# Block transposes on VectorE, x^T through a scratch, and up blocks in six equal pairs

### Which function is being tuned?

```python
w = exp(weight_gen - max(weight_gen, -1)); w = w / (sum(w, -1) + 1e-9)
x_pad = concatenate([zeros((B, 6, D)), x], axis=1)
x_unf = x_pad[:, arange(S)[:, None] + arange(7)[None, :]].reshape(B, S, 7, 8, 24)
a = einsum('bshk,bskhg->bshg', w, x_unf).reshape(B * S, D)
g = a @ w_gate
out = (g * (1 / (1 + exp(-g))) * (a @ w_val)) @ w_out
```

### What does the change do?

The last step of the convolution writes its sum in blocks of 32 columns. From group 2 on, VectorE transposes the 32x32 blocks of it in one instruction (slot 6), ScalarE copies the result to a high part and VectorE subtracts (slot 7). Eight DMAs put both parts into a scratch in HBM in the order of x^T, and ten fetch `xt`, `swap` and `tail` of both parts, each half of the rows where it is needed. The columns of x^T stand in another order, so each output store becomes four DMAs. TensorE transposes for groups 0 and 1 alone, and the PSUM banks alternate without a break. The runs of down products stand behind up blocks 1, 3, 5, 7, 9 and 11, and one run each stands behind the first pass of up blocks 2 and 4.

```diff
@@ -65,30 +65,33 @@
 CONV_OF_FIRST = [0, 2, 2, 1, 2, 2, 1, 1, 1, 0, 0, 0]
 CONV_OF_SECOND = [2, 2, 2, 2, 2, 2, 1, 0, 0, 0, 0, 0]
 AHEAD_SLOT = 9
-XT_SLOT = 8
-FIRST_XT_SLOT = 9
+PE_GROUPS = 2
+PE_XT_SLOT = 9
+TURN_SLOT, SPLIT_SLOT = 6, 7
+LATE_RUN_SLOTS = (2, 4)
 RUNS_IN_SLOT = [
     (),
-    (((-4, 1), (-3, 0)), ((-3, 1), (-2, 0)), ((-2, 1), (-1, 0)), ((-1, 1),)),
-    (),
+    (((-3, 1), (-2, 0)), ((-2, 1), (-1, 0))),
+    (((-1, 1),),),
     (((0, 0),),),
     (((0, 1), (1, 0)),),
-    (),
     (((1, 1), (2, 0)), ((2, 1), (3, 0))),
     (),
-    (((3, 1), (4, 0)), ((4, 1), (5, 0)), ((5, 1),)),
-    (((6, 0),),),
+    (((3, 1), (4, 0)), ((4, 1), (5, 0))),
     (),
-    (((6, 1), (7, 0)), ((7, 1), (8, 0))),
+    (((5, 1), (6, 0)), ((6, 1), (7, 0))),
+    (),
+    (((7, 1), (8, 0)), ((8, 1), (9, 0))),
 ]
 RUNS_OF_FIRST = RUNS_IN_SLOT[:5] + [
     (((1, 1), (2, 0)),),
...
@@ -174,8 +185,12 @@
         prod = [sb(f"prod{i}", [P, GX]) for i in range(2)]
         attn = sb("attn", [P, GX])
-        attn_main = sb("attn_main", [P, GT, P])
-        attn_tail = sb("attn_tail", [P, GT * TAIL])
+        attn_parts = sb("attn_parts", [P, GX])
+        attn_main = attn_parts[:, 0:GT * P].rearrange("p (t c) -> p t c", t=GT)
+        attn_tail = attn_parts[:, GT * P:GX]
+        attn_blocks = attn_parts[:].rearrange("p (b t c) -> p t b c", b=CBLOCKS, t=GT)
         xt_hi = [sb(f"xt_hi{i}", [P, GCOLS], F32R) for i in range(2)]
...
@@ -191,6 +206,13 @@
         hid_lo = [sb(f"hid_lo{i}", [P, GCOLS], F32R) for i in range(RING)]
         out_half = sb("out_half", [P, GX])
         out_sb = [sb(f"out_sb{i}", [P, GX]) for i in range(2)]
+        turned = sb("turned", [P, GX], F32R)
+        turned_hi = sb("turned_hi", [P, GX], F32R)
+        flipped = [[nc.dram_tensor(f"flipped_{part}{i}", (D, GCOLS), F32) for part in ("hi", "lo")]
+                   for i in range(2)]
         ps = ctx.enter_context(nc.psum_tensor("ps", [P, 8 * 512], F32))
         gate_ps = [ps[:, i * 512:(i + 1) * 512] for i in (0, 2)]
...
@@ -391,29 +407,60 @@
                              x_own[0:1, 0:SLAB - back * D]).then_inc(slab_loaded[par], 16)
             def store(g, par, shift=FIRST_GROUP):
                 sp.wait_ge(out_copied, g + 1)
-                sp.dma_start(out_own[:, bass.ds((g + shift) * GX, GX)], out_sb[par][:]).then_inc(out_free[par], 16)
+                for t in range(GT):
+                    rows = slice(t * BLOCK, (t + 1) * BLOCK)
+                    sp.dma_start(out_quarters[:, :, bass.ds((g + shift) * GX + t * D, D)],
+                                 out_sb[par][rows, :].rearrange("p (r d) -> p r d", d=D)).then_inc(
+                        out_free[par], 16)
+            def flip(g, par, turn):
+                for h, (ready, src) in enumerate(((turned_high, turned_hi), (turned_low, turned))):
+                    sp.wait_ge(ready, g - PE_GROUPS + 1)
+                    dst = flipped[par][h][:, :].rearrange("(b i) (r e) -> r i b e", i=BLOCK, r=QUARTERS)
+                    for r in range(QUARTERS):
+                        rows = slice(r * BLOCK, (r + 1) * BLOCK)
+                        sp.dma_start(dst[r], src[rows, :].bitcast(F32).rearrange(
+                            "p (b e) -> p b e", b=CBLOCKS)).then_inc(put[par][h], 16)
+                for h, (x_t, swap, tail) in enumerate(((xt_hi, swap_hi, tail_hi), (xt_lo, swap_lo, tail_lo))):
+                    sp.wait_ge(put[par][h], 16 * PUTS * (turn + 1))
+                    src = flipped[par][h]
+                    for dst, rows in ((x_t[par][:], slice(0, P)), (swap[par][LOWER, :], UPPER),
+                                      (swap[par][UPPER, :], LOWER), (tail[par][LOWER, :], slice(P, D)),
+                                      (tail[par][UPPER, :], slice(P, D))):
+                        sp.dma_start(dst.bitcast(F32), src[rows, :]).then_inc(got[par][h], 16)
             load_slab(2, 0)
-            with sp.Fori(1, (NG - 4) // 2) as it:
-                load_slab(2 * it + 1, 1)
-                store(2 * it - 2, 0)
-                load_slab(2 * it + 2, 0)
-                store(2 * it - 1, 1)
-            load_slab(NG - 3, 1)
-            store(NG - 6, 0)
-            load_last(NG - 2, 0)
-            store(NG - 5, 1)
-            load_last(NG - 1, 1)
-            for g in range(NG - 4, NG - 1):
+            load_slab(3, 1)
+            with sp.Fori(0, (NG - 6) // 2) as it:
+                store(2 * it, 0)
+                flip(2 * it + 2, 0, it)
+                load_slab(2 * it + 4, 0)
+                store(2 * it + 1, 1)
+                flip(2 * it + 3, 1, it)
+                load_slab(2 * it + 5, 1)
+            for n in range(NG - 5, NG):
+                g = n - 1
                 store(g, g % 2, FIRST_GROUP if g + FIRST_GROUP < NG else FIRST_GROUP - NG)
-            last = out_own[:, (FIRST_GROUP - 1) * GX:FIRST_GROUP * GX].rearrange("p (l h d) -> p h l d", l=2, h=2)
+                if n + 1 < NG:
+                    flip(n + 1, (n + 1) % 2, (n + 1) // 2 - 1)
+                if NG - 2 <= n + 3 < NG:
...
@@ -437,34 +484,39 @@
         @block.tensor
         def _(pe):
-            def transposes(g, par):
-                b = xt_bank(g, par)
+            def transposes(g):
+                b = 1 - g
                 for i in range(GT + GT // 2):
-                    src = attn_main[:, i, :] if i < GT else attn_tail[:, (i - GT) * P:(i - GT + 1) * P]
+                    if i < GT:
+                        src, at, tiles, t = attn_main[:, i, :], 0, GT, i
+                    else:
+                        src, at, tiles, t = attn_tail[:, (i - GT) * P:(i - GT + 1) * P], GT * HALF, GT // 2, i - GT
                     for rows, dst in ((LOWER, gate_ps[b]), (UPPER, value_ps[b])):
-                        last = nc.tensor.transpose(dst[:, i * HALF:(i + 1) * HALF], src[rows, :],
-                                                   ident[rows, rows])
+                        dst = dst[:, at:at + tiles * HALF].rearrange("p (q t c) -> p t q c", q=2, c=BLOCK)
+                        last = nc.tensor.transpose(dst[:, t], src[rows, :], ident[rows, rows])
                 last.then_inc(xt_ready, 1)
-            def up(n, j, par, first, final=False):
+            def up(n, j, par, first, behind_first_pass=()):
                 if j == 0 and first:
                     pe.wait_ge(xt_hi_done, 1)
+                elif j == 0 and n < PE_GROUPS:
+                    pe.wait_ge(x_twin, 4 * n + 2)
                 elif j == 0:
-                    pe.wait_ge(x_twin, 4 * n + 2)
+                    pe.wait_ge(got[par][0], 16 * GETS * (n // 2))
                 if first and j * P % WCOLS == 0:
                     c = j * P // WCOLS
                     if c > 0:
                         pe.wait_ge(weights_lo, c)
-                q, b = slot(n, j), bank(n, par, j, final)
-                if j == xt_slot(n) + 1 and not final:
+                q, b = slot(n, j), bank(n, j)
+                if first and j == PE_XT_SLOT + 1:
                     pe.wait_ge(hid_done, q)
-                elif j == xt_slot(n) + 2 and not final:
-                    pe.wait_ge(xt_split, 2 * n + 4)
+                elif first and j == PE_XT_SLOT + 2:
+                    pe.wait_ge(xt_split, 4)
                 elif first and j == 1:
                     pe.wait_ge(xt_split, 2)
                 elif j > 0 or not first:
...
@@ -484,6 +536,8 @@
                     pe.wait_ge(first_lo, len(DIFF_BANKS))
                 both(up_hi[:, 0, :], xt_hi[par], start=True)
+                for run in behind_first_pass:
+                    down(run)
                 both(up_lo[:, 0, :], xt_hi[par])
                 if opening:
                     pe.wait_ge(first_swap, SWAPS // 2)
...
@@ -495,6 +549,8 @@
                 both(up_lo[:, 2, :], tail_hi[par])
                 if opening:
                     pe.wait_ge(xt_split, 1)
+                elif j == 0 and n >= PE_GROUPS:
+                    pe.wait_ge(got[par][1], 16 * GETS * (n // 2))
                 both(up_hi[:, 0, :], xt_lo[par])
                 if opening:
...
@@ -560,20 +616,25 @@
                 n, j, half, _ = run[-1]
                 taken["ended"] = half * (slot(n, j) + 1)
-            def group(n, par, first=False, final=False):
+            def group(n, par, first=False):
                 for j in range(MT):
-                    up(n, j, par, first, final)
-                    runs = (RUNS_OF_FIRST if first else RUNS_IN_SLOT)[j]
+                    runs = []
+                    for run in (RUNS_OF_FIRST if first else RUNS_OF_LAST if n == NG - 1 else RUNS_IN_SLOT)[j]:
+                        if run[0][0] >= 0:
+                            runs.append([(n, k, half, first) for k, half in run])
+                        elif not first:
+                            runs.append([(n - 1, MT + k, half, False) for k, half in run])
+                    if j in LATE_RUN_SLOTS:
+                        up(n, j, par, first, runs)
+                        continue
```

(105 more changed lines are left out.)

### What did one profiled run look like?

The page is one execution under the profiler, slowest core; times in us unless marked ns, Lnnn a source line. Parts: engine busy times, 40 slices in busy tenths (PEclk is TensorE's granted clock), DMA queues, the critical chain, the costliest instruction groups (busy, mean ns, idle before and its releaser), DMA issues.

```text
span 1267.0 us, 32607 instructions
## 1 busy us (share of the span) xinstructions
PE 1251.3 (99%) x13467; PEld 1104.9 (87%) x13467; DVE 978.8 (77%) x1410; ACT 655.8 (52%) x1133; POOL 6.6 (1%) x14
## 2 busy tenths in 40 slices
PE   6999999999999999999999999999999999999998
PEld 4888888888888888888888888888888888888887
DVE  8998878778877778777788777887778877777743
ACT  6554565545655446555465554555555555544553
POOL 0000000000000000000000000000000000100000
PEclk9999999999999999999999999999999999999999
DMA  9111100111011111001110111100111101110000
GB/s 307 47 45 45 37 22 33 45 45 46 14 41 37 45 46 34 24 33 45 45 45 14 38 40 45 45 25 33 33 45 45 45 14 38 39 45 14 14 14 14
DMA packets 13953, 53.31 MB, mean 42 GB/s; under 512 B 1392, under 2 KB 5232, under 8 KB 13680
## 3 DMA queue, kind: packets, MB, share of 16 engines
q1 hardware_dynamic: 13808, 51.25, 11.8%
HBM read 38.66 MB, written 12.58 MB: 40 GB/s over the span
## 4 chain that ended last, share of the span: by engine, by line
PE 98%; DVE 2%; DMA 0%; ACT 0%; issue 0%; DVEq 0%; ACTq 0%
PE ps L476 61%; PE ps L530 35%; PE ps L477 1%; PE ps L447 1%; DVE prod L769 0%; DVE attn L774 0%; DMA probs<-in_weight_gen 0%; PE ps L585 0%; DVE up_lo L847 0%; DVE probs L903 0%; DVE stat L901 0%; DVE attn L769 0%; DVE attn_main L780 0%; DVE hid_lo L805 0%; DVE out_sb L820 0%
## 5 line engine op out<-in xcount | busy, mean ns | idle before, releaser
L690 ACT ACTIVATE silu<-ps 128x512 f32<-128x512 f32 x384 | 230.1, 599 | 462.9 <-PE ps L476 461.3
L530 PE MATMUL ps<-down_w,hid_hi 64*128 64x384 f32 x3072 | 458.3, 356 | 0.0
L863 DVE TENSOR_TENSOR hid<-ps,silu 128x512 f32<-128x512 f32 x384 | 264.2, 688 | 198.9 <-PE ps L477 98.1
L530 PE MATMUL ps<-down_w,hid_lo 64*128 64x192 f32 x3072 | 389.9, 250 | 0.0
L530 PEld LDWEIGHTS ps<-down_w,hid_lo 64*128 64x128 f32 x3072 | 293.1, 187 | 10.7
L530 PEld LDWEIGHTS ps<-down_w,hid_hi 64*128 64x128 f32 x3072 | 288.4, 184 | 8.8
L805 DVE TENSOR_TENSOR hid_lo<-hid,hid_hi 128x512 fp32r<-128x512 f32 x384 | 262.3, 683 | 9.9 <-ACT hid_hi L665 9.9
L665 ACT CAST hid_hi<-hid 128x512 fp32r<-128x512 f32 x384 | 235.9, 614 | 28.1 <-PE ps L530 28.0
L769 DVE TENSOR_TENSOR prod<-slab,probs 128x768 f32<-128x768 f32 x192 | 182.8, 953 | 3.7
L774 DVE TENSOR_TENSOR attn<-attn,prod 128x768 f32<-128x768 f32 x160 | 152.3, 952 | 0.0
L476 PE MATMUL ps<-xt_hi,up_hi 64*128 64x512 f32 x384 | 150.5, 392 | 0.7 <-DVE up_lo L847 0.7
(11 more groups left out here) (92 smaller groups left out, 2654.9 us busy)
## 6 DMA issues: line engine op xcount, KB each, us to landing
slab<-in_x SPq DMA_DIRECT2D x29, 960.0 KB
out<-out_sb SPq DMA_DIRECT2D x31, 384.0 KB, 2.3
probs<-in_weight_gen SPq DMA_DIRECT2D x1, 2912.0 KB, 16.9
slab<-in_x SPq DMA_DIRECT2D x2, 840.0 KB
up_raw<-in_moe_w_gate SPq DMA_DIRECT2D x4, 288.0 KB, 9.7
down_raw<-in_moe_w_out SPq DMA_DIRECT2D x2, 576.0 KB, 7.1
up_raw<-in_moe_w_val SPq DMA_DIRECT2D x4, 192.0 KB, 10.3
slab<-in_x SPq DMA_DIRECT2D x2, 288.0 KB, 4.3
```

The costliest lines, as they stand in the source:

```text
L530: last = nc.tensor.matmul(down_ps[:, place(t), 0:width], part[rows, t * P:(t + 1) * P], down_w[rows, j, 0:width], start=enters and (j, hal ...
L690: nc.scalar.activation(silu[j % 2][:], gate_ps[bank(n, par, j, final)], ACT.Silu).then_inc(silu_done, 1)
L863: nc.vector.tensor_tensor(hid[j % RING][:], value_ps[bank(n, par, j, final)], silu[j % 2][:], ALU.mult).then_inc(hid_done, 1)
```

### What were the times without the change?

| what | before |
|---|---|
| time, median of 3 runs | 1268.7 us (1268.66 to 1270.01) |
| profiled execution: its own time / its span | 1268.78 us / 1267.0 us |
| granted TensorE clock, mean | 0.999 |
| TensorE products busy | 1251.3 us (99%) |
| TensorE weight loads busy | 1104.9 us (87%) |
| VectorE busy | 978.8 us (77%) |
| ScalarE busy | 655.8 us (52%) |
| DMA moved | 53.31 MB, mean 42 GB/s |

### Did it help?

The edit cost 0.72% of the run time.

The changed kernel takes 1279.3 us (1273.9 to 1280.8, 6 runs) against 1268.7 us before: ratio 1.0072 with an interval of 1.0062 to 1.0083, so it is 0.7% slower, where 0.9% faster was forecast. Its profiled execution took 1279.44 us, with a span of 1277.7 us; the span before was 1267.0 us.

What follows compares the result with a forecast made beforehand. TensorE, busy 99% of the span, was taken to bound the kernel: 1268.7 - 12.9 (transposes) + 1.5 (runs inside an up block) = 1257.3 us. It predicted 1257.5 us, range 1251 to 1269, with chance 0.8 of faster.

Steps and rivals of the forecast that it cites:

- ScalarE loses about 5 us of copies a group, so neither should hold TensorE: Other engines beside TensorE: VectorE had 1.8 us idle, ScalarE sheds about 5 us a group, so neither makes TensorE wait.
- Two puts and two sets of gets ... give an estimate of 8 us: New x^T path through HBM: from low part ready at about 628.5 us to landed at 636 to 637 us.
- two to three us of slack: Start of the next group, about 639.4 us: x^T, there at 636 to 637 us, would be 2 to 3 us early.
- The strongest way to the other side: x^T path: gets queue or block transpose is slow, 1 us late every group, about 1287 us; chance of slower 0.14.
- The transposes, 0.43 us a group, 12.9 us in all: TensorE's stream: transposes of 30 of the 32 groups removed, saving 0.43 us each, 12.9 us.
- Runs put inside an up block cost 0.05 us a group: Two down-product runs behind an up block's first pass: added switches between product kinds cost 0.05 us a group, 1.5 us.

### Why was the prediction wrong?

The forecast was 1257.5 us, faster by 0.9%; the kernel took 1279.3 us, slower by 0.7%. The work taken from TensorE did shorten its groups, by 15.1 us, but new waits and a longer start and end cost some 26 us. Two things that the forecast held to be free make up most of that, 10.1 and 9.3 us, and each was taken away on the chip.

- **"ScalarE loses about 5 us of copies a group, so neither should hold TensorE."** This step failed, and it is the largest cause: 10.1 us in the trace. ScalarE's program changed in length, and as the trace's code packets read, the top of its loop came to stand just ahead of the end of a piece of code. Behind each of five branches back, the cast to the high part started 2.0 to 3.7 us after the silu ahead of it, where 0.50 us is usual, when one more piece had come; TensorE then waited for the low part of the hidden values, and the group was 1.4 to 2.5 us longer each time. With ScalarE's loop written out the kernel took 1266.5 us; with the loop kept and only moved by 48 tiny instructions it took 1266.2 us, and no code packet of ScalarE's followed any of those branches. Both are 13 us below 1279.3 and faster than before. That ScalarE was busy only half the time said nothing of this. The new order of the down products asks for this cast one run (1.15 us) earlier than the old one, so it may have a share in the loss, which was not measured.
- **"Two puts and two sets of gets ... give an estimate of 8 us", and two to three us of slack.** This step failed too: 9.3 us in the trace. VectorE had the low part ready 11.0 us ahead of the group's start, as forecast; the 8 us behind that were 12.0 us. The estimate counted bytes and the landing time of one store. SyncE needs 0.4 to 0.6 us for each of 18 DMAs, 10.4 us in a row, with some 3 us of landing behind the last: 13 us from the first issue of a group. The last piece came 1.1 us after the group's start in the median, where the forecast had it 2.4 to 3.4 us ahead, and 11 of 29 groups waited for it. With ten fetches made six, at the same bytes but with rows out of place (so its output is not the wanted one), and ScalarE's loop written out, the kernel took 1258.6 us against 1266.5. With an eighth of the fetched bytes and as many DMAs the changed kernel took 1269.5 us: landing is a part of the same sum. The last piece came 1.6 us sooner with the six fetches and 1.1 us sooner with the fewer bytes, and each cleared the waits.
- **The strongest way to the other side** was named rightly in kind, x^T late, but as 1 us in every group and 1287 us. It came to 9.3 us, since the low part is first needed 1.4 us into a group and the lateness lies about that point.
- **The transposes, 0.43 us a group, 12.9 us in all.** Right in kind. An undisturbed group went from 38.73 to 38.21 us, 0.52 us less, 15.1 us over groups 2 to 30, where the forecast had 0.38 net of the runs' cost; how much of the 0.52 is the transposes and how much the new order of the down products was not taken apart.
- **Runs put inside an up block cost 0.05 us a group.** This term was assumed, not read from a row, and as a net effect it had the wrong sign: with both put behind their blocks instead, up blocks 3 and 4 with their runs took 0.19 us a group longer and the kernel 5.7 us longer.
- **Terms that were not in the sum.** The last group's output in eight DMAs rather than two: 5.5 us instead of 2.6 from VectorE's last sum to the end, the last group 2.0 us longer in all. Groups 0 and 1 are 1.6 us longer. Six groups with softmax steps lose 0.5 us each, at up blocks 4 and 9 (2.9 us). The larger part, at block 4, was gone when the two runs stood behind whole blocks; the rest stays open.

With both causes taken away the time was 1258.6 us (1256.7 us of span), close to the 1257.5 us that the forecast gave, but this is in part luck. The groups in the middle became 12.9 us shorter, where the forecast had 11.4 us for all; 1.6 us in groups 0 and 1 and 1.1 us in the last group, which were not in the sum, went the other way. One caution: the causes do not add up exactly by the medians (without ScalarE's loop 12.8 us, where the trace shows 10.1). Runs of the changed kernel differ by up to 7 us among themselves, and the waits for x^T took between 4.5 and 9.5 us in traces of kernels with the same path for it.

### What carries over to other kernels?

Cost a chain of DMAs on one queue as the number of issues times the issue time of one, plus the landing of the last; here bytes came second (an eighth of the fetched bytes took 1.1 us off some 13). Taking work from an engine with idle time can still lengthen its critical step: look at what each engine does right behind a branch back, and compare the trace with a kernel whose loop is written out or shifted by some instructions. A lateness that sits about the point of need is paid in some groups and not in others, so the median of arrival has to be read with its spread.

### What did the runs show of the hardware that was not expected?

- Where a loop stands in an engine's program was worth 10 us in the trace: 48 one-column copies added ahead of ScalarE's loop took the time from 1279.3 to 1266.2 us, and the code packets of queue 14 from 40 to 16.
- A releaser's name can hide a code fetch: 2.60 us of ScalarE's idle time were put down to a TensorE product, and ended 1.4 us after a code packet had come.
- The issue of a DMA from SyncE mostly took between 0.38 and 0.6 us, whether it fetched 256, 128 or 16 KB: in the changed kernel 0.58 us for `xt_lo` (256 KB) and 0.60 us for `swap_lo` (128 KB), and still 0.60 us when `swap_lo` was 16 KB.
- The low part's DMAs, sent from GpSimd's queue, landed in 4.7 us in the median, up to 10.0, and the kernel was 98.6 us slower than with the same DMAs from SyncE, some 29 us of it by a lower granted clock (0.978 against 0.999); why they land later was not sought.
- A block transpose of 128x768 float32 on VectorE took 0.98 us, as much as its other steps of that size (0.95 us).
